# Layer 1 in token tiles of 320 and 256 instead of 288 and 288

## The diff under test

`TS = (320, S - 320)` replaces the two halves of 288 tokens (`HT`). All matmuls, Mish operations, splits, drains and stores of an even tile of layer 1 have 320 columns, those of an odd one 256; their number stays the same. The query scores stay in two regions of 288 tokens, so the transposition of batch 0's first part takes two instructions. The folded weights, layer 2 and the attention of the other batches keep their shapes.

```diff
+    TS = (320, S - 320)
...
-        g_all1 = sb(whole, "g_all1", [P, 2, HT])
+        g_all1 = sb(whole, "g_all1", [P, 2, TS[0]])
...
-            return slice(0, S) if half is None else slice(half * HT, (half + 1) * HT)
+            return slice(0, S) if half is None else slice(half * TS[0], TS[0] + half * TS[1])
...
+        def tile_start(T):
+            return T // 2 * S + T % 2 * TS[0]
+
+        def tiles_for(tokens):
+
+            return sum(tile_start(T) < tokens for T in range(NT1))
...
-                sp.wait_ge(y1_stored, 16 * KC * -(-(t + 1) * TN // HT))
+                sp.wait_ge(y1_stored, 16 * KC * tiles_for((t + 1) * TN))
...
-                tokens = slice(T % 2 * HT, (T % 2 + 1) * HT)
+                nt = TS[T % 2]
+                tokens = slice(T % 2 * TS[0], T % 2 * TS[0] + nt)
...
-                    nc.tensor.matmul(h1_ps[c % 2][:, 0:HT], w_hi, x_hi, start=r == 0, stop=False)
+                    nc.tensor.matmul(h1_ps[c % 2][:, 0:nt], w_hi, x_hi, start=r == 0, stop=False)
...
-                    gh, gl = g_hi[:, n % 4, 0:HT], g_lo[:, n % 4, 0:HT]
-                    nc.tensor.matmul(y_ps[j][:, 0:HT], w_out_hi[:, c, js], gh, start=c == 0, stop=False)
+                    nt = TS[T % 2]
+                    gh, gl = g_hi[:, n % 4, 0:nt], g_lo[:, n % 4, 0:nt]
+                    nc.tensor.matmul(y_ps[j][:, 0:nt], w_out_hi[:, c, js], gh, start=c == 0, stop=False)
...
-                nc.scalar.activation(g_all1[:, n % 2, :], h1_ps[n % 2][:, 0:HT], ACT.Mish).then_inc(mish_ready, 1)
+                nt = TS[n // FC % 2]
+                nc.scalar.activation(g_all1[:, n % 2, 0:nt], h1_ps[n % 2][:, 0:nt], ACT.Mish).then_inc(mish_ready, 1)
...
-                    nc.vector.transpose(t2_part(u).rearrange("p t n -> p (t n)"), halves(at(G))[:, half, 0:HT]
-                                        ).then_inc(t2_ready, 1)
+
+                    part, first = t2_part(u).rearrange("p t n -> p (t n)"), TS[0] - HT
+                    if half == 0:
+                        nc.vector.transpose(part[:, HT:TS[0]], at(G)[:, 512:512 + first])
+                        nc.vector.transpose(part[:, 0:HT], at(G)[:, 0:HT]).then_inc(t2_ready, 1)
+                    else:
+                        nc.vector.transpose(part, at(G)[:, 512 + first:512 + HT]).then_inc(t2_ready, 1)
```

More of the change, by code:

```diff
@@ L126, in unit_blocks @@
             half = unit(u)[1]
-            return slice(0, NB) if half is None else slice(half * NB // 2, (half + 1) * NB // 2)
+            return slice(0, NB) if half is None else slice(half * TS[0] // 32, (TS[0] + half * TS[1]) // 32)
         def unit_tokens(u):
             half = unit(u)[1]
-            return slice(0, S) if half is None else slice(half * HT, (half + 1) * HT)
+            return slice(0, S) if half is None else slice(half * TS[0], TS[0] + half * TS[1])
         ident_zero, ident_ready = sem("ident_zero"), sem("ident_ready")
@@ L234, in store_y1 @@
                     sp.wait_ge(y_drained, T * KC + j + 1)
-                    sp.dma_start(x_layer1[j * P:(j + 1) * P, T * HT:(T + 1) * HT], y_sb[:, j, 0:HT]).then_inc(y1_stored, 16)
+                    sp.dma_start(x_layer1[j * P:(j + 1) * P, tile_start(T):tile_start(T + 1)], y_sb[:, j, 0:TS[T % 2]]
+                                 ).then_inc(y1_stored, 16)
             def store_y2(T):
@@ L482, in up1 @@
                     x_hi, x_lo = (x[b % 2][:, r, tokens] for x in (a2_hi, a2_lo))
-                    nc.tensor.matmul(h1_ps[c % 2][:, 0:HT], w_hi, x_hi, start=r == 0, stop=False)
-                    nc.tensor.matmul(h1_ps[c % 2][:, 0:HT], w_hi, x_lo, start=False, stop=False)
-                    last = nc.tensor.matmul(h1_ps[c % 2][:, 0:HT], w_lo, x_hi, start=False, stop=r == NR - 1)
+                    nc.tensor.matmul(h1_ps[c % 2][:, 0:nt], w_hi, x_hi, start=r == 0, stop=False)
+                    nc.tensor.matmul(h1_ps[c % 2][:, 0:nt], w_hi, x_lo, start=False, stop=False)
+                    last = nc.tensor.matmul(h1_ps[c % 2][:, 0:nt], w_lo, x_hi, start=False, stop=r == NR - 1)
                 last.then_inc(h_done, 1)
@@ L498, in down1 @@
                     js = slice(j * P, (j + 1) * P)
-                    gh, gl = g_hi[:, n % 4, 0:HT], g_lo[:, n % 4, 0:HT]
-                    nc.tensor.matmul(y_ps[j][:, 0:HT], w_out_hi[:, c, js], gh, start=c == 0, stop=False)
-                    nc.tensor.matmul(y_ps[j][:, 0:HT], w_out_hi[:, c, js], gl, start=False, stop=False)
-                    last = nc.tensor.matmul(y_ps[j][:, 0:HT], w_out_lo[:, c, js], gh, start=False, stop=c == FC - 1)
+                    nt = TS[T % 2]
+                    gh, gl = g_hi[:, n % 4, 0:nt], g_lo[:, n % 4, 0:nt]
+                    nc.tensor.matmul(y_ps[j][:, 0:nt], w_out_hi[:, c, js], gh, start=c == 0, stop=False)
+                    nc.tensor.matmul(y_ps[j][:, 0:nt], w_out_hi[:, c, js], gl, start=False, stop=False)
+                    last = nc.tensor.matmul(y_ps[j][:, 0:nt], w_out_lo[:, c, js], gh, start=False, stop=c == FC - 1)
                     if c == FC - 1:
@@ L620, in drain_y @@
             def drain_y(T):
-                n = HT if T < NT1 else TN
+                n = TS[T % 2] if T < NT1 else TN
                 for j in range(KC):
@@ L639, in round_g1 @@
                     wait_down(act, n - 4)
-                nc.scalar.copy(g_hi[:, n % 4, 0:HT], g_all1[:, n % 2, :]).then_inc(g_hi_ready, 1)
+                nt = TS[n // FC % 2]
+                nc.scalar.copy(g_hi[:, n % 4, 0:nt], g_all1[:, n % 2, 0:nt]).then_inc(g_hi_ready, 1)
             def tanh_h(n):
@@ L829, in lo_g1 @@
                 dve.wait_ge(g_hi_ready, n + 1)
-                nc.vector.tensor_tensor(g_lo[:, n % 4, 0:HT], g_all1[:, n % 2, :], g_hi[:, n % 4, 0:HT].bitcast(F32),
+                nt = TS[n // FC % 2]
+                nc.vector.tensor_tensor(g_lo[:, n % 4, 0:nt], g_all1[:, n % 2, 0:nt], g_hi[:, n % 4, 0:nt].bitcast(F32),
                                         ALU.subtract).then_inc(g_lo_ready, 1)
```

## What the kernel has to compute

```python
# q, k, v: (8, 8, 576, 64); p: (8, 8, 32, 64); w_in: (512, 2048), w_out: (2048, 512) of each layer
p_packed = sm_attn(p, k, v)                # softmax(scale * p k^T) v: 32 packed rows a head
out = sm_attn(q, p_packed, p_packed)       # softmax over the 32 packed rows
x = out.transpose(0, 2, 1, 3).reshape(8 * 576, 512)
h = x @ w1_in                              # layer 1
x = (h * np.tanh(softplus(h))) @ w1_out    # Mish
h = x @ w2_in                              # layer 2
return (h - np.tanh(h)) @ w2_out
```

## Baseline

| | before |
|---|---|
| median of 3 timed runs | 1518.57 us |
| the profiled execution's own time | 1517.92 us |
| its span in the trace | 1516.1 us, mean granted TensorE clock 0.999 |
| TensorE (PE) busy | 1494.4 us, 99% of the span |
| weight loads (PEld) busy, overlapping PE | 1299.5 us, 86% |
| ScalarE (ACT) / VectorE (DVE) busy | 559.1 us, 37% / 519.2 us, 34% |
| chain that ended last | PE 97%, DVE 1%, ACT 1% |
| matmuls of layer 1, 288 columns | 4608 |
| matmuls of layer 2, 512 columns | 3456 |

### Its profile

How to read it: one execution, slowest core, us unless ns; L and a number is a source line. 1 busy time by engine, 2 the same in 40 slices (tenths; PEclk the granted TensorE clock), 3 DMA queues, 4 the chain that set the end, 5 groups by cost and what they waited for, 6 DMA issues and landing times.

```text
span 1516.1 us, 23406 instructions
## 1 busy us (share of the span) xinstructions
PE 1494.4 (99%) x9968; PEld 1299.5 (86%) x9968; DVE 519.2 (34%) x940; ACT 559.1 (37%) x1103; POOL 47.5 (3%) x42
## 2 busy tenths in 40 slices
PE   6899999999999999999999999999999999999999
PEld 3889999898999999999888888888888888888887
DVE  5543343424334343544422222222222222222222
ACT  4655454555545454555322222222222222222212
POOL 0000000000000000000110000101000010101000
PEclk9999999999999999999999999999999999999999
DMA  8833233323333230234201010010101000010000
GB/s 266 269 109 121 91 117 97 112 83 121 105 94 118 93 119 10 72 114 141 71 1 56 0 37 20 13 44 1 56 0 56 0 28 29 0 56 1 28 1 28
DMA packets 57528, 105.31 MB, mean 69 GB/s; under 512 B 3664, under 2 KB 18000, under 8 KB 57424
## 3 DMA queue, kind: packets, MB, share of 16 engines
q1 hardware_dynamic: 57424, 103.82, 20.9%
HBM read 84.93 MB, written 18.87 MB: 68 GB/s over the span
## 4 chain that ended last, share of the span: by engine, by line
PE 97%; DVE 1%; ACT 1%; issue 0%; DMA 0%; SPq 0%; ACTq 0%
PE y_ps L502 9%; PE y_ps L501 9%; PE y_ps L500 9%; PE h_ps L523 9%; PE h_ps L521 9%; PE y_ps L537 9%; PE y_ps L535 9%; PE h_ps L522 9%; PE y_ps L536 9%; PE h_ps L483 5%; PE h_ps L485 4%; PE h_ps L484 4%; PE at_ps L412 2%; PE at_ps L370 1%; PE at_ps L352 1%; PE at_ps L392 1%
## 5 line engine op out<-in xcount | busy, mean ns | idle before, releaser
L644 ACT ACTIVATE t_h<-h_ps 128x512 f32<-128x512 f32 x144 | 86.1, 598 | 599.6 <-PE h_ps L523 599.6
L500 PE MATMUL y_ps<-g_hi,w_out_hi 128*128 128x288 f32 x1024 | 301.9, 295 | 0.0
L502 PE MATMUL y_ps<-g_hi,w_out_lo 128*128 128x288 f32 x1024 | 301.5, 294 | 0.0
L501 PE MATMUL y_ps<-g_lo,w_out_hi 128*128 128x288 f32 x1024 | 301.1, 294 | 0.0
L839 DVE TENSOR_TENSOR g_lo<-g_all,g_hi 128x512 fp32r<-128x512 f32 x144 | 99.7, 693 | 557.2 <-ACT g_hi L649 557.2
L830 DVE TENSOR_TENSOR g_lo<-g_all,g_hi 128x288 fp32r<-128x288 f32 x256 | 117.7, 460 | 341.8 <-ACT g_hi L640 340.6
L521 PE MATMUL h_ps<-up_hi,w_in_hi 128*128 128x512 f32 x576 | 224.1, 389 | 0.0
L523 PE MATMUL h_ps<-up_hi,w_in_lo 128*128 128x512 f32 x576 | 224.1, 389 | 0.0
L522 PE MATMUL h_ps<-up_lo,w_in_hi 128*128 128x512 f32 x576 | 224.1, 389 | 0.0
L535 PE MATMUL y_ps<-w_out_hi,g_hi 128*128 128x512 f32 x576 | 224.1, 389 | 0.0
L536 PE MATMUL y_ps<-w_out_hi,g_lo 128*128 128x512 f32 x576 | 224.1, 389 | 0.0
(11 more groups left out here) (85 smaller groups left out, 1529.7 us busy)
## 6 DMA issues: line engine op xcount, KB each, us to landing
w_in_raw<-in_moe_w_in SPq DMA_DIRECT2D x32, 1024.0 KB, 5.1
kT<-in_k SPq DMA_DIRECT2D x16, 576.0 KB, 4.0
v_nat<-in_v SPq DMA_DIRECT2D x16, 576.0 KB, 4.5
qT<-in_q SPq DMA_DIRECT2D x16, 576.0 KB, 4.0
x_layer<-y_sb SPq DMA_DIRECT2D x64, 144.0 KB, 1.9
up_lo<-x_layer SPq DMA_DIRECT2D x9, 1024.0 KB, 5.1
out_y<-y_sb SPq DMA_DIRECT2D x36, 256.0 KB, 2.3
w_raw<-in_moe_w_out SPq DMA_DIRECT2D x16, 512.0 KB, 3.8
```

What stands on the lines that cost most here:

```text
L500: nc.tensor.matmul(y_ps[j][:, 0:HT], w_out_hi[:, c, js], gh, start=c == 0, stop=False)
L501: nc.tensor.matmul(y_ps[j][:, 0:HT], w_out_hi[:, c, js], gl, start=False, stop=False)
L502: last = nc.tensor.matmul(y_ps[j][:, 0:HT], w_out_lo[:, c, js], gh, start=False, stop=c == FC - 1)
```

## A guess before measuring

TensorE was taken to bound layer 1, with zero change over its matmul pairs; a start 0.9 us later and about 1.2 us of filled waits nearly cancel, giving 1518.4 us, range 1515.8 to 1522.5.

## Measured

Change in run time: +0.22%.

The changed kernel takes 1521.02 us (median of 15 runs, 1519.41 to 1523.44), the kernel before 1517.97 us beside it (15 runs, 1516.65 to 1519.0). The ratio is 1.0022, with a 95% interval of 1.0015 to 1.0029: about 3 us slower. The profiled execution took 1521.16 us, its span is 1519.4 us.

A forecast was written before the change was run, and what follows sets the result against it.

The forecast's parts named there:

- the straight line: Layer 1: matmul time linear through 132.2 ns at 288 and 226.2 at 512 columns, giving 145.6 at 320, 118.8 at 256.
- a sum of zero: Layer 1: matmuls of 320 and 256 columns take 264.4 ns together, as two of 288; zero over 2304 pairs.
- the rival named: Layer 1: 256 columns still take 132.2 ns, giving 1549 us; slightly above 118.8, a few us; slower by over 0.2%: 0.20.
- what longer matmuls cover: Tile 0: longer matmuls fill 0.3 to 0.6 us of each of three waits, about 1.2 us in all.
- no new wait in the odd tiles: Odd tiles, behind the exponentials: some 54 shorter matmuls take 0.7 of 2.0 us slack, so no wait opens.
- the start: First tile's attention: VectorE's chain of about 14 operations and two small transpositions make TensorE wait 0.9 us longer.
- the likeliest case: Whole kernel: time within 0.2% of before, chance 0.70.

## Review

### Why the prediction was right and wrong

**The main cause of the loss.** Layer 1 is bound by TensorE, and the pitch of its matmuls, the time from one start to the next, is not linear in columns. With 288 columns a matmul starts every 132.0 ns, with 320 every 146.7, with 256 every 120.0. A pair of 320 and 256 takes 266.7 ns against 264.0 for two of 288, though columns and matmuls are the same in number. That is 0.79 us a batch in the last batch, where nothing else runs between the chunks. With the matmuls alone put back to 288 columns from batch 1 on, this batch was back at 76.106 us (76.105 before, 76.898 changed). That kernel as a whole took 1518.33 us, only half of the gain expected, since TensorE then waited in twelve places for VectorE's copy, which its shorter matmuls no longer covered, 2.6 us in all. With even tiles in the otherwise changed code the kernel took 1518.02 us, the time of before.

**Wrong: the straight line.** The prediction drew a line through 132.2 ns at 288 columns and 226.2 ns at 512, and read 145.6 and 118.8 ns from it, 264.4 together, so a sum of zero. Both values came out some 1.1 ns too low (146.7 and 120.0 measured). The line was drawn from a size that is itself cheap: 256, 320 and 512 columns take columns / 2.4 GHz plus 13.3 ns (120.0, 146.7 and, by the mean distance of starts in layer 2, 226.7), and 288 only plus 12.0. The 226.2 ns were also misread by 0.5: the 1326 matmuls counted in 300 us include some that only reach into that window; but a steeper line through 288 columns still gives the same sum. Two sizes fix a line, but do not show that there is one. The sum of zero should have been 5.55 us over the seven batches from batch 1 on, 7 x 0.793.

**Half right: the rival named.** A floor under short matmuls, so that 256 columns take a little above 118.8 ns, was named as the way to a few us more. The cost in the measured direction was there, but it was no floor at 256: 320 columns lost as much as 256. A dearer short matmul shows one step lower: 224 columns take 111.5 ns, 18.2 above columns / 2.4 GHz, and with tiles of 352 and 224 the kernel took 1532.57 us.

**Right in size by luck, and too small in scope: what longer matmuls cover.** The prediction had the longer matmuls of tile 0 shorten three waits there, 4.2 and 2.0 us together, by 0.3 to 0.6 us each and about 1.2 in all. Only the two waits that make up the 4.2 us lie in tile 0. The one of 2.0 us ends at 8.55 us, long before tile 0 starts at 27.09, and stayed at 2.0. The other two went to 2.9 us, 0.65 less each and 1.3 in all, both of them waits for VectorE's copy ahead of the packed rows. It did not see that the same place pauses in every later even tile: from the last matmul to the packed rows it is 0.33 us on average before and 0.24 after, while ahead of the scores of the same tile, where TensorE does not wait, it is 0.22 and 0.24. So a pause of 0.11 us went away twice in each of six batches, 12 x 0.11 = 1.3 us gained, and tiles 2 to 15 should have grown by 5.55 - 1.3 = 4.25 us; they grew by 4.19.

**Right: no new wait in the odd tiles.** VectorE's result came 2.0 us early in the tightest odd tile, and the shorter matmuls were to take 0.7 of them. PE has no idle time in tiles 2 to 15 after the change (607.90 busy of 607.90 us).

**Mis-sized, and within the spread: the start.** The first matmul of layer 1 was forecast 0.9 us later, since VectorE's chain ahead of it works on 32 columns more. From VectorE's first transposition of query scores to that matmul it is 10.40 us before (16.69 to 27.09) and 10.90 after (16.60 to 27.50), so the chain grew by 0.5. Where the matmul comes in an execution scatters by more than that: with the same first tile of 320 tokens it came at 26.17 us in the run with the matmuls of 288 from batch 1 on, and with even tiles at 26.45. From the first matmul to tile 2 it is 95.35 us before and 94.29 after; the granted clock of that stretch was 0.98 and 1.00, as TensorE fell to the lower of its two levels (1.2 of 2.4 GHz) for 3.4 us after its wait of 2.4 us in tile 0 before. At half the rate 3.4 us cost about 1.7, an estimate that is more than the whole gain. With even tiles this stretch took 96.17 us, and with 320 tokens in tile 0 again but 288 columns later 96.54, so this gain is not shown to be the change's.

**The sum.** +0.42 (start), -1.06 (batch 0), +4.19 (tiles 2 to 15) and -0.25 (layer 2, into which the last 24 matmuls of tile 15 fall, now 12 ns shorter each) make the 3.3 us by which the spans differ. The range of 1515.8 to 1522.5 us held the time, by its width and not by the mechanism; the likeliest case, no change, did not come.

**What stays open.** Why 264 to 312 columns are cheaper (10.8 to 12.9 ns above columns / 2.4 GHz, where 256 and 320 have 13.1 and 13.3). At 288 the distances are uneven, 130, 131 and 135 ns in turn, where 320 and 256 repeat one value to a nanosecond. And where the tile's tokens begin seems to count as well: in the last batch of the kernel before, the up matmuls of 288 columns that read from token 288 on take 133.2 ns on average, those from token 0 on 131.6.

### What to carry to other kernels

Where one engine is busy all the time, its rate at the exact sizes used is the whole forecast: at 99% busy, 1% of the pitch in layer 1 was worth 6 us, more than all waits moved. A line through two sizes is not enough for a third one; measure the pitch at the new size, and one run with another size in each tile measures a dozen of them. Keep a size that has been tuned to the cheap end of such a curve, unless the new one has been measured too.

### What was not expected of the hardware

The part of a matmul's pitch that does not scale with columns belongs to the full clock. In tile 0, at the lower level of the granted clock (1.2 of 2.4 GHz), matmuls of 288 columns start every 0.24 us:

```profile
58.10 0.45 PE L484 MATMUL h_ps<-a_lo,up_hi 128*128 128x288 f32 x1
58.34 0.45 PE L485 MATMUL h_ps<-a_hi,up_lo 128*128 128x288 f32 x1
58.58 0.45 PE L483 MATMUL h_ps<-a_hi,up_hi 128*128 128x288 f32 x1
```

That is 288 columns / 1.2 GHz with nothing added, while at 2.4 GHz 12.0 ns are added, and 13.3 at 256, 320 and 512 columns. The Trainium skill, page "TensorE: Matmul & The Clock Gate", section "Back-to-back issue gap", gives N / 1.2 for the cold clock and N / 2.4 + 2.5 ns for the warm one, as the gap of an isolated matmul of N columns. This trace agrees with the first (240 ns at 288 columns) and not with the second, for its stream of fp32r matmuls (120.0 ns at 256 columns, where the second gives 109.2).

The same page, section "LDWEIGHTS (loading the stationary operand)", puts a weight load at columns / 1.2, which by that would be 106.7 ns for 128 columns, as an estimate. The trace before records 188 ns for one on average, overlapped by the matmuls, and so does not show this figure. A pitch bound by it from below would be in keeping with 111.5 ns at 224 columns, but no run here varied the weight load, so this was not tested. It does not explain the loss at 320.
